# A linear-attention and expert kernel: leaky relu by two ScalarE reads, top merges on ScalarE, a later subtraction, fewer top updates, no loop

## The chip, the cores and the metric

One core of a Trainium2 chip runs the whole program. The metric is device time in microseconds (us). The kernel before was run three times: 2130.54, 2129.3 and 2132.79 us, median 2130.54. One further execution was profiled; all rows below come from it.

## The reference

Three parts run one after the other, all in float32:

```
mag = sqrt(a_re^2 + a_im^2);  a_n = a * min(mag, 0.999) / (mag + 1e-6)     # complex decay
for t in range(768):                                                       # per batch (4) and head (8), 48 x 48 state
    S = a_n[t] * S (complex, per row);  S_re += outer(k[t], v[t]);  y[t] = q[t] @ S_re
x = y as 3072 tokens x 384
p = domain_probs / (sum + 1e-9);  out = sum over 4 experts of p[:, e] * (max(x @ w1[e], 0) @ w2[e])      # 1024 wide
h = out @ w_in (2048 wide);  result = max(0.01 * h, h) @ w_out
```

The last line is the leaky relu of the title.

## The kernel before

**Attention.** The recurrence is done in chunks of 128 steps: 6 chunks (c = 0 to 5) for each of 4 batches, 24 in all (n = 0 to 23), each for all 8 heads. In a chunk the decayed queries Q and keys K are built in 7 doubling levels on VectorE: `products_q` (p0 to p6) and `sum_q` (q0 to q6) multiply and add for Q, `products_k` (r0 to r6) and `sum_k` (a1 to a6) for K; GpSimd prepares the decay products T by `join` (t0 to t6). ScalarE lays Q out for TensorE (`expand`, x1 to x7) and copies the half of K that does not change (`copy_k`, k0 to k6). TensorE makes score blocks, s0 to s7, into the PSUM tile sc, and `merge` on VectorE (m0 to m7) copies the blocks of a level into the score matrix A by a predicated copy. m6 and m7 are the two largest blocks. Then TensorE transposes K (t), forms the output yps from A and from the carried state (y), and forms the chunk's share of the next state (u). The step "y" on ScalarE copies yps into xt (the high part, fp32r), the step "y" on VectorE subtracts it for the low part (line 757), and `state` (s) updates the state. The norm of the decay for the next chunk (n1 to n4, and a, b, c on GpSimd) runs along. Chunk 0 of a batch has no state to read, and chunk 5 has none to pass on, but all levels are computed for both.

**Experts and the last matmuls.** Tokens go in 8 blocks of 384 (G0 to G7). A block has 48 slots j: 32 for the experts (4 times 8), 16 (j = 32 to 47, J1 = 32) for the leaky relu part. In a slot TensorE runs `mlp_in` (9 matmuls into one of two PSUM buffers of hps; float32 is split into a high and a low fp32r part, three products) and `mlp_out` of the slot three before (LAG = 3, 9 matmuls into ops). Between them stand:

- slots 0 to 31: ScalarE's relu writes the high part of hid (line 546), VectorE's `low` (line 848) reads hps once more and writes the low part. `mlp_in` of a slot waits for `low` of two slots before.
- slots 32 to 47: ScalarE copies 0.01 times hps to act_t (line 549); VectorE takes the `max` of hps and act_t (line 824); ScalarE copies that to the high part (`gate_hi`, line 572); VectorE's `low` (line 852), placed two slots later, subtracts. `mlp_in` waits for the `max` of two slots before, `mlp_out` for `low` of its own slot.

At slot 32 the expert sum is combined (line 794), transposed, copied to x2t by ScalarE (line 540) and subtracted by VectorE (line 816). VectorE combines an expert's result also in slots 11, 19 and 27.

**Order.** Each engine has its own queue, written out by hand: the tables `PE_AT`, `ACT_AT`, `DVE_AT` and `POOL_AT` name what an engine does for the attention in which of a chunk's 16 slots; a plus sign means the next chunk. Three chunks run beside a block's 48 slots: a block G is computed while the three chunks of the next one are attended. So `phases` first attends chunks 0 to 2 alone (here the weights are also split into high and low parts, on ScalarE and GpSimd, and stored), then runs G0 with chunks 3 to 5, up to G6 with chunks 21 to 23, and G7 alone. G1 to G4 are two rounds of a hardware loop (`Fori`) with two blocks in each; G0, G5, G6 and G7 are written out. In the loop the semaphore counts to wait for are worked out in registers.

SyncE issues all transfers: weights four slots ahead, inputs of the chunks, the split weights in the first stage and G0.

The engines agree by semaphores: masked counts merges, h_act, h_gate, h_hi and h_lo the steps of the hidden tile, y_hi and y_evd the two steps of yps, k_rdy and k_cpd the K levels, q_rdy and q_prod those of Q.

## Time and profile before

| | |
|---|---|
| runs of the kernel before | 2129.3, 2130.54, 2132.79 us |
| profiled execution, first to last instruction | 2126.1 us |
| TensorE matmul busy | 1790.9 us (84%) |
| VectorE busy | 1668.3 us (78%) |
| ScalarE busy | 704.2 us (33%) |
| GpSimd busy | 898.1 us (42%) |
| mean granted TensorE clock | 0.937 of full speed |

Of the profiled execution only its span is given; what lies before its first and behind its last instruction is not shown. PE is TensorE, PEld its weight load, DVE VectorE, ACT ScalarE, POOL GpSimd. A timeline row gives start and duration in us, the engine, the line of the kernel, the operation, the tile written and those read, and in brackets how long the engine stood idle before and what released it. Two operations in a row on one engine overlap by about 0.1 us in the records.

### The profile page before, as it was taken

Reading aid. Unit: us, or ns where it says so; the run is one execution under the profiler, and the core shown is the slowest. Engines: PE = TensorE matmul, PEld = TensorE weight load, DVE = VectorE, ACT = ScalarE, POOL = GpSimd, SP = SyncE. Lnnn points to the kernel's source line nnn. Section 1 sums busy time; section 2 is a strip of 40 time slices with the busy share of each in tenths; the row PEclk is TensorE's granted clock in tenths of the full one; section 3 lists DMA queues with packets and bytes.
Section 4 is the critical chain, followed back from the end, with each engine's and each line's share of the span. In section 5 each row is a group of like instructions: output and inputs, shape, how many; then the busy total and the mean of one; then the engine's idle time right before and its main releaser. Section 6 shows DMA issues by size and latency. Waiting matters only on the chain.

```text
span 2126.1 us, 33413 instructions
## 1 busy us (share of the span) xinstructions
PE 1790.9 (84%) x11112; PEld 1751.4 (82%) x11112; DVE 1668.3 (78%) x2139; ACT 704.2 (33%) x1314; POOL 898.1 (42%) x999
## 2 busy tenths in 40 slices
PE   1444579888899899898899798898998898999999
PEld 1444579878899798888899798898898898899999
DVE  8998897788886987967976987968977887966223
ACT  2233334243233342333332442333332342323112
POOL 6875764635523524515514435416425335320000
PEclk9566699899999999999999999999999999999999
DMA  2665489775664564554664555654655555545876
GB/s 60 174 200 158 141 272 320 246 237 185 187 197 139 162 202 155 175 166 147 188 193 147 164 185 158 182 168 150 203 182 155 167 176 167 167 159 182 265 223 219
DMA packets 154675, 389.28 MB, mean 183 GB/s; under 512 B 17024, under 2 KB 47744, under 8 KB 152192
## 3 DMA queue, kind: packets, MB, share of 16 engines
q1 hardware_dynamic: 154496, 387.04, 58.2%
q8 instruction: 95, 1.56, 0.3%
q14 instruction: 84, 0.69, 0.1%
HBM read 344.51 MB, written 42.47 MB: 182 GB/s over the span
## 4 chain that ended last, share of the span: by engine, by line
PE 42%; DVE 39%; issue 16%; ACT 1%; DVEq 1%; POOL 1%; DMA 0%; ACTq 0%; SPq 0%; POOLq 0%
PE ops L995 16%; PE hps L981 15%; DVE pk L674 7%; DVE pq L654 6%; DVE pq L655 6%; PE yps L937 5%; DVE pk L673 4%; DVE A L700 3%; PE sc L897 2%; DVE K L686 2%; DVE hid L848 2%; DVE Q L680 2%; PE sc L950 1%; DVE hid L852 1%; PE sc L912 1%
## 5 line engine op out<-in xcount | busy, mean ns | idle before, releaser
L995 PE MATMUL ops<-wb,hid 128*128 128x384 f32 x3456 | 682.4, 342 | 34.6 <-DVE hid L852 33.8
L995 PEld LDWEIGHTS ops<-wb,hid 128*128 128x128 f32 x3456 | 598.8, 190 | 42.0 <-DVE hid L852 26.3
L981 PE MATMUL hps<-xt,wa 128*128 128x384 f32 x2304 | 467.6, 348 | 99.0 <-DVE hid L848 97.3
L981 PEld LDWEIGHTS hps<-xt,wa 128*128 128x128 f32 x2304 | 419.7, 196 | 112.8 <-DVE hid L848 57.3
L897 PE MATMUL sc<-qx,K 128*128 128x128 f32 x2304 | 322.2, 300 | 103.4 <-DVE K L686 98.8
L897 PEld LDWEIGHTS sc<-qx,K 128*128 128x128 f32 x2304 | 317.3, 216 | 109.4 <-issue 88.8
L546 ACT ACTIVATE hid<-hps 128x384 fp32r<-128x384 f32 x256 | 125.8, 492 | 667.4 <-PE hps L981 665.6
L470 ACT ACTIVATE qx<-Q 64x512 f32<-64x512 f32 (+1 forms) x336 | 202.6, 603 | 251.4 <-DVE Q L680 229.3
L981 PE MATMUL hps<-x2t,wa 128*128 128x384 f32 x1152 | 227.3, 344 | 30.9 <-DVE act_t L824 25.3
L981 PEld LDWEIGHTS hps<-x2t,wa 128*128 128x128 f32 x1152 | 205.3, 193 | 40.5 <-DVE act_t L824 18.9
L848 DVE SCALAR_TENSOR_TENSOR hid<-hps,hid 128x384 fp32r<-128x384 f32 x256 | 139.7, 546 | 117.5 <-ACT hid L546 117.4
L216 POOL TENSOR_TENSOR n_sq<-n_mag,n_err 128x512 f32<-128x512 f32 x23 | 31.9, 1387 | 433.3 <-ACT n_err L453 433.3
L674 DVE TENSOR_TENSOR pk<-K,T 128x512 f32<-128x512 f32 x144 | 182.5, 1267 | 0.0
L654 DVE TENSOR_TENSOR pq<-Q,T 128x512 f32<-128x512 f32 x168 | 174.3, 1038 | 0.6
L655 DVE TENSOR_TENSOR pq<-Q,T 128x512 f32<-128x512 f32 x168 | 171.0, 1018 | 0.0
L680 DVE TENSOR_TENSOR Q<-pq 128x512 f32<-128x512 f32 x168 | 159.9, 952 | 11.4 <-ACT qx L470 7.6
L686 DVE TENSOR_TENSOR K<-pk 128x512 f32<-128x512 f32 x144 | 166.2, 1154 | 2.4
L700 DVE COPY_PREDICATED A<-masks,sc 128x512 f32<-128x512 int32 x168 | 149.5, 890 | 15.2 <-PE sc L897 13.9
L757 DVE TENSOR_TENSOR xt<-yps,xt 128x384 fp32r<-128x384 f32 x24 | 13.4, 558 | 174.0 <-ACT xt L521 174.0
L387 POOL TENSOR_TENSOR pt<-T 128x512 f32<-128x512 f32 (+6 forms) x168 | 136.5, 813 | 0.0
L549 ACT ACTIVATE act_t<-hps 128x384 f32<-128x384 f32 x128 | 62.8, 491 | 216.2 <-issue 101.6
L422 POOL TENSOR_TENSOR w_split<-w_raw,w_split 128x768 fp32r<-128x768 f32 x48 | 99.4, 2075 | 74.3 <-ACT w_split L568 74.3
(95 smaller groups left out, 2132.3 us busy)
## 6 DMA issues: line engine op xcount, KB each, us to landing
wa<-split SPq DMA_DIRECT2D x384, 384.0 KB, 3.3
wb<-split SPq DMA_DIRECT2D x384, 384.0 KB, 4.0
split<-w_split SPq DMA_DIRECT2D x48, 768.0 KB, 4.2
ins<-heads_in SPq DMA_DIRECT2D x48, 384.0 KB, 7.6
w_raw<-w SPq DMA_DIRECT2D x64, 192.0 KB, 4.4
vd<-values SPq DMA_DIRECT2D x24, 192.0 KB, 3.7
out<-acc SPq DMA_DIRECT2D x8, 576.0 KB, 3.4
w_raw<-w_in SPq DMA_DIRECT2D x16, 192.0 KB, 4.7
```

The costliest lines, as they stand in the source:

```text
L387: pool.tensor_tensor(u2, second[:, ::-1], Tl[:, 1:3, :, 0], ALU.mult).then_inc(t_step, 1)
L470: act.activation(dst[r, 0:planes, :, hf, :].rearrange("p s a (t m) -> p (s a) t m", m=m), src[r].rearrange("p s (a t) m -> p (s a) t m", a ...
L654: dve.tensor_tensor(tmp[0], q, re(0), ALU.mult).then_inc(q_prod, 1)
L655: dve.tensor_tensor(tmp[1], q[:, ::-1], im(0), ALU.mult).then_inc(q_prod, 1)
L674: dve.tensor_tensor(tmp[3], k[:, ::-1], im(1), ALU.mult).then_inc(k_prod, 1)
L680: dve.tensor_tensor(half(Q[:, c % 2], m, 1), tmp[0], tmp[1], ALU.add).then_inc(q_rdy, 1)
L686: dve.tensor_tensor(half(K[:, l % 2], m, 0), tmp[2], tmp[3], ALU.subtract).then_inc(k_rdy, 1)
L700: dve.copy_predicated(A[:].rearrange("p h (j two m) -> p h j two m", two=2, m=m)[:, :, :, 1, :], masks[:, s - 1].rearrange("p (j m) -> p j ...
L848: dve.scalar_tensor_tensor(h[:, 1], hps[:, j % 2, 0:TB], 0.0, h[:, 0].bitcast(F32), ALU.max, ALU.subtract).then_inc(h_lo, 1)
L897: mm = pe.matmul(sc[:, s % 2, cols], ins[:, c % 2, 1, a] if s == 1 else K[:, s % 2, pl, cols], qx[:, s % 2, pl, a].rearrange("p h t -> p ( ...
L981: mm = pe.matmul(hps[:, j % 2, 0:TB], w[:, a, k], x[:, c, k], start=(k + a + c == 0), stop=(k == KT_ - 1 and a == 1))
L995: mm = pe.matmul(ops[:, t, 0:DM], hid[:, j % RH, a, t * C:(t + 1) * C], wb[:, j % RB, c], start=first and a + c == 0, stop=last and a == 1)
```

## The change

- Leaky relu: ScalarE reads each hps tile twice with a parametric relu of slope 0.01 (`Prelu`), once into the high part of hid and once into act_t. The `max` on VectorE and `gate_hi` on ScalarE are gone. `low` of a leaky slot stands one slot later instead of two, and `mlp_in` waits for ScalarE's second read instead of the `max`.
- Top merges: m6 and m7 are done by ScalarE in slots 10 and 11, as two copies and one copy without a mask, counted by a semaphore of their own (merged).
- Subtraction: the step "y" goes from slot 13 to slot 14 on ScalarE and VectorE; on VectorE p0 and r0 of the next chunk come ahead of it, q0 stays behind it.
- Unread top updates: the level 6 products and sum of Q are left out for chunk 0, those of K and its copy for chunk 5; the semaphores are raised all the same.
- Loop: all blocks are written out.

```diff
 ACT_AT = {0: ["k1"], 1: ["n1"], 2: ["x3", "n2"], 4: ["k2", "x4"], 5: ["k3", "x5"], 6: ["x6"], 7: ["k4"],
-          8: ["x7", "k5"], 10: ["k6"], 12: ["t"], 13: ["+k0", "y", "+x1"], 14: ["+v"], 15: ["s", "+x2"]}
+          8: ["x7", "k5"], 10: ["m6", "k6"], 11: ["m7"], 12: ["t"], 13: ["+k0", "+x1"], 14: ["y", "+v"],
+          15: ["s", "+x2"]}
 DVE_AT = {0: ["p1", "q1", "m0"], 1: ["r1", "a1", "m1"], 2: ["p2", "r2"], 3: ["q2", "m2", "n1"],
           4: ["a2", "p3", "q3", "n2"], 5: ["m3", "r3", "a3", "p4", "q4"], 6: ["n3", "m4", "n4", "r4"],
-          7: ["a4", "p5", "q5", "m5"], 8: ["r5", "a5", "p6", "q6"], 9: ["m6", "r6"], 10: ["a6", "m7"],
-          12: ["+q"], 13: ["y"], 14: ["+p0", "+r0", "+q0"], 15: ["s"]}
+          7: ["a4", "p5", "q5", "m5"], 8: ["r5", "a5", "p6", "q6"], 9: ["r6"], 10: ["a6"],
+          12: ["+q"], 13: ["+p0", "+r0"], 14: ["y", "+q0"], 15: ["s"]}
...
-        def phases(eng, phase):
+        def phases(phase):
 
             phase((0, 0), None)
-            phase((0, 1), (0, 0))
-            with eng.Fori(0, B - 2) as b:
-                phase((b + 1, 0), (b, 1))
-                phase((b + 1, 1), (b + 1, 0))
-            phase((B - 1, 0), (B - 2, 1))
-            phase((B - 1, 1), (B - 1, 0))
+            for g in range(NBLK - 1):
+                phase(((g + 1) // 2, (g + 1) % 2), (g // 2, g % 2))
             phase(None, (B - 1, 1))
...
+                if l == LV - 1 and c[1] == CB - 1:
+                    act.sem_inc(k_cpd, 1)
+                    return
                 act.activation(half(K[:, l % 2], m, 1), half(K[:, (l - 1) % 2], m, 1), ACT.Copy).then_inc(k_cpd, 1)
+
+            def merge(n, s):
+
+                act.wait_ge(sc_done, n * 8 + s + 1)
+                act.wait_ge(y_done, floor(n))
+                act.wait_ge(zeroed, 1)
+                act.wait_ge(masked, n * 6 + 6)
+                m = 1 << (s - 1)
+                src = sc[:, s % 2].rearrange("p (h t) -> p h t", h=H)
+                for j in range(64 // m):
+                    at = 2 * m * j
+                    act.activation(A[at:at + m, :, at + m:at + 2 * m], src[at:at + m, :, j * m:(j + 1) * m],
+                                   ACT.Copy).then_inc(merged, 1)
...
                         else:
                             act.wait_ge(h_lo, G * SL + j - RG + 1)
-                            act.activation(act_t[:, (j - J1) % RG], hps[:, j % 2, 0:TB], ACT.Copy, scale=0.01)\
+                            act.activation(hid[:, j % RH, 0], hps[:, j % 2, 0:TB], ACT.Prelu, alpha=0.01)\
+                                .then_inc(h_leak, 1)
+                            act.activation(act_t[:, (j - J1) % RG], hps[:, j % 2, 0:TB], ACT.Prelu, alpha=0.01)\
                                 .then_inc(h_act, 1)
-                        if j > J1:
-                            gate_hi(G, j - 1)
-                        elif j == 0 and has_before(G):
-                            gate_hi(G - 1, SL - 1)
...
-
-            def gate_hi(G, j):
-                act.wait_ge(h_gate, G * J2 + j - J1 + 3)
-                act.activation(hid[:, j % RH, 0], act_t[:, (j - J1) % RG], ACT.Copy).then_inc(h_hi, 1)
...
+                if l == LV - 1 and c == 0:
+                    dve.sem_inc(q_prod, 2)
+                    return
...
+                    if l == LV - 1 and c == CB - 1:
+                        dve.sem_inc(k_prod, 2)
+                        return
...
+                if l == LV - 1 and c == 0:
+                    dve.sem_inc(q_rdy, 1)
+                    return
...
+                if l == LV - 1 and c == CB - 1:
+                    dve.sem_inc(k_rdy, 1)
+                    return
...
-                    dve.wait_ge(masked, n * 8 + 8)
+                    dve.wait_ge(masked, n * 6 + 6)
+                    dve.wait_ge(merged, n * 3 + 3)
...
-                    if moe and j < 2 and has_before(G):
-                        low(G - 1, SL - 2 + j)
-                    if moe and 0 < j < J1 or moe and j > J1 + 1:
-                        low(G, j - 1 if j < J1 else j - 2)
+                    if moe and j == 0 and has_before(G):
+                        low(G - 1, SL - 1)
+                    if moe and j > 0 and j != J1:
+                        low(G, j - 1)
...
-                    steps = DVE_AT.get(j % SLC, []) if att else []
-                    first = 0 if moe and J1 <= j < J1 + 2 else 1
-                    for what in steps[:first]:
-                        attend(att[0], att[1] * CT + j // SLC, what)
-                    if moe and j >= J1:
-                        dve.wait_ge(h_act, G * SL + j + 1)
-                        dve.tensor_tensor(act_t[:, (j - J1) % RG], hps[:, j % 2, 0:TB], act_t[:, (j - J1) % RG],
-                                          ALU.max).then_inc(h_gate, 1)
-                    for what in steps[first:]:
+                    for what in DVE_AT.get(j % SLC, []) if att else []:
                         attend(att[0], att[1] * CT + j // SLC, what)
                 if att is None:
-                    low(G, SL - 2)
                     low(G, SL - 1)
...
-                    dve.wait_ge(h_hi, G * J2 + j - J1 + 1)
+                    dve.wait_ge(h_leak, G * J2 + j - J1 + 1)
+                    dve.wait_ge(h_act, G * SL + j + 1)
                     dve.tensor_tensor(h[:, 1], act_t[:, (j - J1) % RG], h[:, 0].bitcast(F32), ALU.subtract)\
                         .then_inc(h_lo, 1)
...
+                    if s < 7:
+                        pe.wait_ge(masked, floor(n * 6 + s - 1))
+                    else:
+                        pe.wait_ge(masked, n * 6 + 6)
...
             def transpose_k(n, c):
-                pe.wait_ge(masked, n * 8 + 8)
+                pe.wait_ge(merged, n * 3 + 3)
...
-                pe.wait_ge(masked, n * 8 + 8)
+                pe.wait_ge(masked, n * 6 + 6)
...
                 if j < 2:
-                    pe.wait_ge(h_gate, G * J2 + j + 1)
+                    if has_before(G):
+                        pe.wait_ge(h_act, G * SL + j - 1)
                 elif j < J1:
                     pe.wait_ge(h_lo, floor(G * SL + j - 1))
                 elif j < J1 + 2:
                     pe.wait_ge(x2_rdy, G * 3 + 3)
                     pe.wait_ge(h_lo, G * SL + j - 1)
                 else:
-                    pe.wait_ge(h_gate, floor(G * J2 + j - J1 + 1))
+                    pe.wait_ge(h_act, G * SL + j - 1)
```

All other uses of masked count six merges a chunk instead of eight, and `phases` is called without the engine.

## Rows read from the trace of the kernel before

**Rows 1.** The page: its first line, and the chain that ended last, by engine.
```profile
span 2126.1 us, 33413 instructions
...
PE 42%; DVE 39%; issue 16%; ACT 1%; DVEq 1%; POOL 1%; DMA 0%; ACTq 0%; SPq 0%; POOLq 0%
```

**Rows 2.** Busy time by stretch: length; PE, PEld, DVE, ACT, POOL; clock, DMA, GB/s.
```profile
0.00:260.70 260.70, 104.79 (x539) 99.27 (x540) 232.35 (x217) 81.99 (x132) 183.48 (x197) 0.70 0.51 147
521.80:684.90 163.10, 151.29 (x965) 149.11 (x965) 129.75 (x169) 52.04 (x98) 65.69 (x78) 0.97 0.57 173
684.90:764.20 79.30, 68.06 (x430) 65.15 (x428) 69.94 (x98) 32.19 (x63) 35.17 (x39) 0.98 0.53 169
1418.20:1494.70 76.50, 66.33 (x405) 63.96 (x403) 67.37 (x93) 30.12 (x59) 35.19 (x39) 0.96 0.56 174
1494.70:1658.00 163.30, 150.83 (x964) 148.86 (x964) 129.83 (x169) 52.00 (x98) 65.92 (x78) 0.97 0.56 173
...
1903.30:1966.50 63.20, 61.45 (x403) 60.89 (x402) 45.13 (x80) 24.46 (x49) 0.00 (x0) 1.00 0.61 199
```

**Rows 3.** Groups by line: count, busy us, mean ns, idle before and releasers.
```profile
L824 DVE TENSOR_TENSOR act_t<-hps,act_t 128x384 f32<-128x384 f32 x128 | 70.4, 550 | 61.5 <-ACT act_t L549 61.3
L549 ACT ACTIVATE act_t<-hps 128x384 f32<-128x384 f32 x128 | 62.8, 491 | 216.2 <-issue 101.6 <-DVE hid L852 62.4 <-PE hps L981 52.0
L456 ACT ACT_TABLE_LOAD x1 | 1.3, 1283 | 0.0
```

**Rows 4.** Timeline of VectorE, then TensorE: chunk 10, slots 16 to 27 of G2.
```profile
843.63 1.33 DVE L696 COPY_PREDICATED A<-ident,sc 128x1024 f32<-128x1024 int32 x1 [0.32 <-PE sc L881]
...
852.82 1.65 DVE L794 SCALAR_TENSOR_TENSOR acc<-ops,p_nrm,acc 128x384 f32<-128x384 f32 x3
...
885.90 1.65 DVE L686 TENSOR_TENSOR K<-pk 128x512 f32<-128x512 f32 x1
...
890.89 0.55 DVE L848 SCALAR_TENSOR_TENSOR hid<-hps,hid 128x384 fp32r<-128x384 f32 x1
...
891.49 1.85 PE L981 MATMUL hps<-xt,wa 128*128 128x384 f32 x9 [1.33 <-DVE hid L848]
893.19 1.95 PE L897 MATMUL sc<-qx,K 128*128 128x128 f32 x16
...
896.54 1.72 PE L981 MATMUL hps<-xt,wa 128*128 128x384 f32 x9
```

**Rows 5.** Timeline of VectorE, then TensorE: chunk 11, slots 32 to 43 of G2.
```profile
926.32 1.49 DVE L816 TENSOR_TENSOR x2t<-ops,x2t 128x384 fp32r<-128x384 f32 x3 [0.97 <-ACT x2t L540]
930.30 0.56 DVE L824 TENSOR_TENSOR act_t<-hps,act_t 128x384 f32<-128x384 f32 x1 [2.50 <-ACT act_t L549]
...
932.70 1.30 DVE L696 COPY_PREDICATED A<-ident,sc 128x1024 f32<-128x1024 int32 x1
...
977.49 0.74 DVE L686 TENSOR_TENSOR K<-pk 128x512 f32<-128x512 f32 x1
...
983.91 1.72 PE L981 MATMUL hps<-x2t,wa 128*128 128x384 f32 x9
```

**Rows 6.** Timelines of the first stage: chunk 1 on VectorE; chunk 0's end, GpSimd and VectorE.
```profile
164.89 0.72 DVE L700 COPY_PREDICATED A<-masks,sc 128x512 f32<-128x512 int32 x1
...
174.40 0.56 DVE L757 TENSOR_TENSOR xt<-yps,xt 128x384 fp32r<-128x384 f32 x1 [6.32 <-ACT xt L521]
...
176.67 2.29 DVE L680 TENSOR_TENSOR Q<-pq 128x512 f32<-128x512 f32 x1
...
106.55 0.32 POOL L398 MEMSET K<- 128x256 f32 x1
...
110.46 0.96 DVE L673 TENSOR_TENSOR pk<-K,T 128x512 f32<-128x512 f32 x1
```

**Rows 7.** Timeline of TensorE: slot 10 of G1; the loop's edge behind G2.
```profile
570.50 0.79 PE L981 MATMUL hps<-xt,wa 128*128 128x384 f32 x3 [1.33 <-DVE hid L848]
...
1006.27 0.96 PE L981 MATMUL hps<-xt,wa 128*128 128x384 f32 x4 [1.67 <-issue]
```

More of the change, by code:

```diff
@@ L144, in program @@
         masked = sem("masked")
+        merged = sem("merged")
         kt_done = sem("kt_done")
@@ L155, in program @@
         h_act = sem("h_act")
-        h_gate = sem("h_gate")
-        h_hi = sem("h_hi")
+        h_leak = sem("h_leak")
         h_lo = sem("h_lo")
@@ L247, in load_heads @@
                     sp.wait_ge(gaps[c % 2], 2)
-                sp.wait_ge(masked, floor((n - 2) * 8 + 2))
+                sp.wait_ge(masked, floor((n - 2) * 6 + 2))
                 for par in range(2):
@@ L350, in _ @@
                 load_raw(j)
-            phases(sp, phase)
+            phases(phase)
             sp.wait_ge(stored, 16 * (NBLK + 1))
@@ L440, in _ @@
                 join(0, 0, l)
-            phases(pool, phase)
+            phases(phase)
         @block.scalar
@@ L508, in attend @@
                                    vd[:, c % 2].rearrange("p (h w) -> p h w", w=D), ACT.Copy).then_inc(v_pad, 1)
+                elif what[0] == "m":
+                    merge(n, int(what[1]))
                 elif c == CB - 1 and what in "ts":
@@ L559, in phase @@
                         split_high(piece_at(moe, j))
-                if att is None:
-                    gate_hi(G, SL - 1)
             def split_high(j):
@@ L578, in _ @@
                 attend(0, 0, what)
-            phases(act, phase)
+            phases(phase)
         @block.vector
         def _(dve):
-            dve.sem_inc(h_gate, 2)
             dve.sem_inc(o_free, 3)
@@ L692, in merge @@
                 dve.wait_ge(sc_done, n * 8 + s + 1)
-                dve.wait_ge(masked, floor(n * 8 + s))
+                dve.wait_ge(masked, floor(n * 6 + s))
                 dve.sem_inc(passed, 1)
@@ L864, in _ @@
                 attend(0, 0, what)
-            phases(dve, phase)
+            phases(phase)
         @block.tensor
@@ L888, in scores @@
                 else:
-                    pe.wait_ge(masked, floor(n * 8 + s - 1))
+                    if s < 7:
+                        pe.wait_ge(masked, floor(n * 6 + s - 1))
+                    else:
+                        pe.wait_ge(masked, n * 6 + 6)
                     pe.wait_ge(k_rdy, floor(n * 7 + s - 1))
@@ L915, in output @@
             def output(n, b, c):
-                pe.wait_ge(masked, n * 8 + 8)
+                pe.wait_ge(masked, n * 6 + 6)
+                pe.wait_ge(merged, n * 3 + 3)
                 pe.wait_ge(v_pad, n + 1)
@@ L1033, in phase @@
                         mlp_out(G, SL - LAG + i)
-            phases(pe, phase)
+            phases(phase)
 def kernel(q, k, v, a_re, a_im, moe_domain_probs, moe_w1, moe_w2, moe2_w_in, moe2_w_out):
```

## The prediction, before the change was run

> **What bounds the kernel now.** I read the page first, then the busy time by stretch, then the groups by line, then the timelines of VectorE and TensorE in one chunk of each kind. By the page the span is 2126.1 us, and the chain that ended last lies about equally on TensorE and VectorE [rows 1], so neither engine is the bound throughout. By stretch [rows 2]: the first 260.7 us have no expert work, and VectorE is busy for 232 us of them, TensorE for 105. From block G1 on, two thirds of a block (slots 0 to 31, the experts) take 163 us with TensorE at 151; the last third (slots 32 to 47, the leaky relu) takes 79.3 us in G1 (chunk 2 of a batch runs beside it) and 76.5 in G4 (chunk 5), with TensorE at only 66 to 68 and VectorE at 67 to 70. The last third of G6, beside which nothing of a next chunk is prepared, takes 63.2 us with TensorE at 61.5: that is about the floor of such a third, so each of the six others loses some 13 us to VectorE.
>
> In the expert slots the loss has one place. VectorE works without a break from the first merge of a chunk (843.63) to the subtraction `low` of slot 8 (890.89), because that step's list is longer than TensorE's; TensorE waits for `low` three times there, last at 891.49 (1.33 us) [rows 4]. After that it is TensorE that is followed, up to the next chunk's first merge, which itself waited 0.32 us for TensorE (843.63). In the leaky relu slots VectorE has the same list and one `max` more per slot, and two of TensorE's waits hang on it: the next-but-one `mlp_in` waits for the `max` of its buffer, `mlp_out` for `low`. There VectorE first stands for 2.50 us until ScalarE has scaled the first tile (930.30), and then trails to the K sum of level 5 at 977.49 [rows 5].
>
> **The change, part by part.** The sum is made against the profiled execution (span 2126.1 us); its own device time outside the span is not shown, the median of the runs (2130.5) is 4.4 us above the span, and I add that at the end.
>
> *Leaky relu, blocks G0 to G5.* Removed: 128 `max` on VectorE at 550 ns [rows 3]; they follow each other at some 0.47 us since their ends overlap the next start. ScalarE's scaled copy (491 ns) and the copy behind it become two reads of the same buffer; ScalarE works for 30 to 32 us of 76 to 79 there [rows 2], so they cost nothing while it has that idle time. Without that cover each would be 0.49 us between an `mlp_in` and the next-but-one. Without the `max`, VectorE's list in slots 32 to 40 is that of slots 16 to 24 less the three combines. Those slots took 43.92 us from the first merge to the end of the level 5 K sum (843.63 to 887.55), the combines 1.65 of it [rows 4], which leaves 42.3. It can begin right after the x2t subtraction (end 927.81): two products and a Q sum, 1.9 us as in the same chunk now (from the end of the first `max`, 930.8, to the merge at 932.70), then the merge at 929.7. So the K sum ends near 972.0 instead of 978.23 [rows 5]. From there TensorE needs the last scores and one `mlp_out` before `mlp_in` of slot 43: 3.35 us by 893.19 to 896.54 [rows 4], since `mlp_in` of slot 42, which stands behind a `max` now, is done by then. Slot 43 begins at 975.4 instead of 983.91 [rows 5]: 8.5 us. After it nothing held TensorE before, and nothing new does: `low` of slot 40 falls due near 975.5 and its `mlp_out` is reached at 977. Six thirds (G0 to G5) give 51 us. G6 has 63.2 minus 61.5 to give at most; I take 1.5. G7 has no attention beside it and no gap of this kind: 0.
>
> Bounds of the 8.5: below, 5, if VectorE alone comes 6.2 us earlier and one more of its products falls beside GpSimd's work, where a sum of 0.74 us (977.49) takes 1.65 (885.90) and up to 2.29 (176.67) [rows 4 to 6]; above, the 13.3 that G4 lies over G6. I take the middle one, because its template ran with the same GpSimd work.
>
> The rows have ScalarE's read of a 128x384 PSUM tile at 491 ns and VectorE's `max` at 550 [rows 3]. The Trainium skill says the reverse (ScalarE: Activation LUTs, Rules for kernel authors: relu and max belong on VectorE, which it puts at up to three times ScalarE's speed per element in bf16). By that rule a leaky read on ScalarE would be the dearer one and the term would shrink by what it costs there; by the f32 rows the term stands.
>
> *Stage without experts (three chunks).* A chunk's end there is VectorE's own: the last merge (164.89, 0.72 us) releases the transposes, then VectorE waits 6.32 us for yps and ScalarE's copy (174.40), then runs p0, r0 and q0 [rows 6]. Off its path go both top merges (0.6 each as followed: 1.2 us), and p0 and r0 (174.96 to 176.67: 1.7) move into that wait. The sum of q0 took 2.29 where a sum alone takes 0.7; whether it escapes GpSimd is open: half of 1.6. Chunks 1 and 2 gain 3.7 each. Chunk 0 also drops the level 6 Q products and sum, 3.3 us (887.55 to 890.89 [rows 4]), but the K product of the next chunk waits for GpSimd's memset of K, which ended at 106.87 with the product at 110.46 [rows 6]: 3.6 at most. Together 11.0 us; 5.1 if only p0 and r0 count, 17 if nothing clips.
>
> *Top merges and xt subtraction beside the experts.* The merges stand in slots 9 and 10, behind the last `low` that TensorE waited for, and the yps stage in slots 12 to 15 is TensorE's: 0. If that cover went, the merges would be worth 0.7 us each. On ScalarE they are three copies in slots where it stood idle; what is queued behind them, the K copy of level 6, is needed two slots later. Copying the next chunk's products ahead of the xt subtraction lets the state update wait for one `mlp_in` more, still ahead of its readers in the next slot.
>
> *Unread top updates.* The level 6 Q update goes for chunk 0 of a batch, which stands in slots 0 to 15 of G1, G3 and G5. It precedes `low` of slot 8, so the third TensorE wait goes: 1.33 us at 570.50 [rows 7], in each of the three: 4.0. The level 6 K update of chunk 5 stands behind the last wait: 0.
>
> *Order of `low`.* It now follows in the next slot in both parts, so at a block's start one `low` (0.55 [rows 4]) stands ahead of the first merge, in a wait, rather than behind it: 6 x 0.5 = 3.0.
>
> *Loop written out.* The looped G1 and the unlooped G5 agree, 163.10 and 163.30 us [rows 2], so waits on register values cost nothing and more code costs nothing. The loop's edge shows as 1.67 us on TensorE [rows 7], once: 1.7.
>
> Sum: 51 + 1.5 + 11.0 + 4.0 + 3.0 + 1.7 = 72.2 us. Span 2053.9; time 2058.
>
> **Rivals.**
> (a) *VectorE stays the bound* in the leaky relu: the tighter list meets GpSimd more, each third gives 5, and the first stage 5.1. For it: sums there already go from 0.74 to 1.65 us. Against: the template contains that. 30 + 1.5 + 5.1 + 4 = 41: 2090 us.
> (b) *TensorE alone remains*: each third falls to the floor of G6, 13.3 x 6 = 80, and the first stage gives 17: 80 + 1.5 + 17 + 9 = 107, 2023 us. Against: the K sum of level 5 is still due late.
> (c) *Activation tables are switched.* The trace has two loads, both within the first microseconds, the second before the first square root with 1283 ns [rows 3], and none later. If the parametric relu is not in the loaded set, each third needs some four switches around the square root of its third slot; 6 x 4 x 1.28 = 31 us if all lie open: up to 2089. For it: nothing in the trace; all functions used so far run without a switch. By the Trainium skill (ScalarE: Activation LUTs, What ACT_TABLE_LOAD costs) a switch is about 2.66 us with its drain, twice the row.
> (d) *ScalarE becomes the pace-maker*, and it gets slower. A buffer of hps is now free only after ScalarE's second read; `mlp_in` two slots on waits for that, and the K and Q copies that VectorE needs are queued behind it. At 0.49 us a read this is covered. If the new function took longer and all 7 x 32 reads lay on TensorE's path, it would pay back the 72 us at 0.81 us a read; at double, 0.98 us, the loss is 7 x 32 x 0.49 = 110, less 72: 2168 us. Against: all rows of ScalarE go by size, not by function.
>
> **How the numbers follow.** Forecast 0.79, (a) 0.08, (b) 0.05, (c) 0.03, (d) 0.05. The time is the forecast's, 2058. The range takes in its bounds, not all at one end together, and most of (a) and (c): 2034 to 2089. A measurement of this kernel can tell about 0.2% (4 us) from no change. Faster: all but (d), 0.95; of (d) 0.02 falls near its break-even (same) and 0.03 beyond it (slower).
>
> **What would show it.** Right, if in the changed profile the last thirds of G1 to G5 take 68 to 71 us, their expert slots stay within 3 us of 163 (less the 1.3 in G1, G3, G5), the first `mlp_in` begins about 10 us earlier, ScalarE shows two table loads and 256 leaky reads near 0.49 us, and no wait of 1.7 us is left at the former loop's edge. Wrong, if the thirds stay above 75, if TensorE waits for ScalarE's second read there, or if VectorE's busy time per third does not fall by the `max` and it still has no gap.

## The result, and the profile after

The changed kernel takes 2081.32 us (median of 4 runs, 2078.52 to 2082.07) against 2131.22 us of the kernel before (4 runs beside them): ratio 0.977, interval 0.9754 to 0.9785, 49.9 us faster. The forecast was 2058 with a range of 2034 to 2089, 72 us faster by its sum. The profiled spans lie 45.9 us apart (2126.1 and 2080.2); what follows is told in these spans.

The page of the kernel after begins (compare [rows 1]):

```profile
span 2080.2 us, 31308 instructions
...
PE 1783.4 (86%) x11112; PEld 1756.3 (84%) x11112; DVE 1587.5 (76%) x1939; ACT 717.5 (34%) x1382; POOL 891.9 (43%) x999
```

VectorE has 81 us less to do than before (1668.3), ScalarE 13 more. The table takes each stage from ScalarE's first read of an hps tile in it to the first such read of the next stage.

| stage | before | after | gain | forecast |
|---|---|---|---|---|
| without experts | 260.7 | 250.5 | 10.2 | 11.0 |
| G0, slots 0 to 31 | 178.2 | 181.0 | -2.8 | 0 |
| leaky thirds of G0 to G5, loop edge in G2's | 82.9, 79.3, 78.4, 79.3, 76.5, 79.3 | 76.8, 75.1, 71.4, 75.2, 71.4, 75.4 | 30.4 | 51 + 1.7 |
| leaky third of G6 | 63.2 | 60.9 | 2.3 | 1.5 |
| slots 0 to 15 of G1, G3, G5, loop edge in G3's too | 76.1, 78.1, 76.2 | 74.5, 74.6, 74.6 | 6.7 | 4.0 + 1.5 |
| slots 0 to 15 of G2, G4, G6 | 78.6, 78.6, 78.7 | 78.7, 78.7, 78.7 | -0.2 | 1.5 |
| slots 16 to 31 of G1 to G6, G7 | 682.0 | 682.6 | -0.6 | 0 |

So most of the miss is in one row: the thirds gave 30.4 us and not 52.7. The busy time by stretch of the kernel after (length; PE, PEld, DVE, ACT, POOL; clock, DMA, GB/s), to be read against [rows 2]:

```profile
0.00:250.50 250.50, 104.07 (x543) 98.28 (x544) 230.35 (x207) 86.14 (x141) 187.40 (x197) 0.68 0.52 149
508.30:669.90 161.60, 149.47 (x964) 147.78 (x965) 126.25 (x164) 53.87 (x104) 64.49 (x78) 0.98 0.57 175
669.90:745.00 75.10, 67.19 (x430) 66.28 (x428) 62.05 (x78) 31.93 (x67) 34.29 (x39) 0.95 0.57 178
1385.30:1456.70 71.40, 63.49 (x405) 62.62 (x403) 57.62 (x71) 29.19 (x61) 33.39 (x39) 0.95 0.60 186
1859.70:1920.70 61.00, 61.00 (x403) 61.00 (x402) 33.31 (x57) 24.49 (x52) 0.00 (x0) 1.00 0.62 205
```

VectorE is lighter by 8 to 10 us a third (62.05 where it had 69.94, 57.62 where it had 67.37), TensorE still has 8 us a third in which it does nothing, and its granted clock there fell from 0.98 and 0.96 to 0.95. In G6 TensorE has no gap any more. The groups by line that answer to [rows 3]:

```profile
L564 ACT ACTIVATE hid<-hps 128x384 fp32r<-128x384 f32 x128 | 62.5, 489 | 235.0 <-issue 183.6 <-PE hps L997 51.3
L566 ACT ACTIVATE act_t<-hps 128x384 f32<-128x384 f32 x128 | 62.4, 487 | 0.0
L858 DVE SCALAR_TENSOR_TENSOR hid<-hps,hid 128x384 fp32r<-128x384 f32 x256 | 139.9, 546 | 134.6 <-ACT hid L561 134.6
L863 DVE TENSOR_TENSOR hid<-act_t,hid 128x384 fp32r<-128x384 f32 x128 | 86.9, 683 | 80.6 <-ACT act_t L566 80.6
```

The leaky reads cost 489 and 487 ns, as a copy did (491), and no table load was added: there are two, as before. In these rows, `low` of an expert slot (L858) takes 546 ns, `low` of a leaky slot (L863) 683. The timeline of G2's third after the change, VectorE, then GpSimd, then TensorE, stands for five of the six (compare [rows 5]):

```profile
907.42 1.49 DVE L835 TENSOR_TENSOR x2t<-ops,x2t 128x384 fp32r<-128x384 f32 x3 [1.07 <-ACT x2t L555]
...
910.75 1.36 DVE L714 COPY_PREDICATED A<-ident,sc 128x1024 f32<-128x1024 int32 x1
...
938.40 0.68 DVE L685 TENSOR_TENSOR pk<-K,T 128x512 f32<-128x512 f32 x1
939.00 1.78 DVE L686 TENSOR_TENSOR pk<-K,T 128x512 f32<-128x512 f32 x1
940.70 1.65 DVE L863 TENSOR_TENSOR hid<-act_t,hid 128x384 fp32r<-128x384 f32 x1
942.27 1.75 DVE L704 TENSOR_TENSOR K<-pk 128x512 f32<-128x512 f32 x1
...
949.39 1.24 DVE L863 TENSOR_TENSOR hid<-act_t,hid 128x384 fp32r<-128x384 f32 x1
950.55 1.75 DVE L685 TENSOR_TENSOR pk<-K,T 128x512 f32<-128x512 f32 x1
...
953.36 1.09 DVE L704 TENSOR_TENSOR K<-pk 128x512 f32<-128x512 f32 x1
...
938.56 1.66 POOL L224 TENSOR_TENSOR n_sq<-n_sq,n_rec 128x512 f32<-128x512 f32 x1 [5.03 <-DVE n_sq L625]
940.30 1.62 POOL L226 TENSOR_TENSOR n_num<-n_num,n_sq 128x512 f32<-128x512 f32 x1
...
944.28 2.02 PE L911 MATMUL sc<-qx,K 128*128 128x128 f32 x16 [1.66 <-DVE K L704]
...
954.71 3.75 PE L911 MATMUL sc<-qx,K 128*128 128x128 f32 x16 [5.27 <-ACTq L487]
958.11 1.98 PE L1011 MATMUL ops<-wb,hid 128*128 128x384 f32 x9
959.93 1.72 PE L997 MATMUL hps<-x2t,wa 128*128 128x384 f32 x9
```

The first merge comes 1.84 us after the x2t subtraction (end 908.91), as forecast. From there VectorE is busy without a break up to the K sum of level 5, which ends at 954.45: 43.7 us and not 42.3 (it was 45.5 before). TensorE's waits, which before were spread over the slots, are now mainly one wait of 5.27 us in front of s7, behind shorter ones of 0.99 and 1.66 (5.25 to 6.4 in the six thirds; the profile names a semaphore of ScalarE here, but the K sum ends just before it, and in G1, G3 and G5 that sum itself is named). Then s7 takes 3.75 us instead of 1.95, and `mlp_in` of slot 43 starts 5.5 us after the K sum instead of 3.35. Two of the `low`s in this chain take 1.65 and 1.24 us where others take 0.55. They did so before the change too, as VectorE's timeline of G2's third before shows:

```profile
964.48 1.61 DVE L852 TENSOR_TENSOR hid<-act_t,hid 128x384 fp32r<-128x384 f32 x1
...
973.15 1.23 DVE L852 TENSOR_TENSOR hid<-act_t,hid 128x384 fp32r<-128x384 f32 x1
```

The busy time by stretch of the place around s7, after the change, has the clock:

```profile
947.80:951.50 3.70, 1.63 (x10) 1.31 (x8) 3.70 (x4) 2.52 (x5) 3.62 (x3) 1.00 0.28 75
951.50:954.70 3.20, 0.00 (x0) 0.02 (x1) 3.17 (x4) 1.48 (x5) 2.98 (x4) 0.52 0.43 159
954.70:958.50 3.80, 3.79 (x17) 3.80 (x18) 3.77 (x5) 0.00 (x0) 3.50 (x5) 0.50 0.00 0
```

While TensorE stood idle, its granted clock went from 1.00 to 0.5 (1.2 GHz), and it stayed there through s7.

From this, two theories for the missing 22 us: the order and the clock on TensorE at the end of the chain, and GpSimd's work beside VectorE, which makes the chain itself long (once GpSimd has started at 938.56, VectorE's 0.7 us operations are stretched to 1.1 to 1.78). The rivals: the parts of the change stand in each other's way, or ScalarE's second read holds the thirds.

### The profile page after: what moved, and what is told of

Its sections match the earlier page's. It is cut to its first block and busy times, and to the rows that moved or that the text cites. A ratio compares the mean times of both kernels' runs of the same rounds, so it can differ in the third digit from the quotient of the medians.

```text
span 2080.2 us, 31308 instructions
## 1 busy us (share of the span) xinstructions
PE 1783.4 (86%) x11112; PEld 1756.3 (84%) x11112; DVE 1587.5 (76%) x1939; ACT 717.5 (34%) x1382; POOL 891.9 (43%) x999
## 5 line engine op out<-in xcount | busy, mean ns | idle before, releaser
L997 PE MATMUL hps<-xt,wa 128*128 128x384 f32 x2304 | 467.6, 348 | 89.7 <-DVE hid L858 89.7
L911 PE MATMUL sc<-qx,K 128*128 128x128 f32 x2304 | 340.5, 311 | 147.9 <-DVE K L704 119.4
L911 PEld LDWEIGHTS sc<-qx,K 128*128 128x128 f32 x2304 | 332.6, 225 | 157.6 <-issue 147.0
L561 ACT ACTIVATE hid<-hps 128x384 fp32r<-128x384 f32 x256 | 125.7, 491 | 696.5 <-PE hps L997 694.9
L858 DVE SCALAR_TENSOR_TENSOR hid<-hps,hid 128x384 fp32r<-128x384 f32 x256 | 139.9, 546 | 134.6 <-ACT hid L561 134.6
L997 PE MATMUL hps<-x2t,wa 128*128 128x384 f32 x1152 | 217.5, 335 | 5.6 <-issue 5.4
L686 DVE TENSOR_TENSOR pk<-K,T 128x512 f32<-128x512 f32 x140 | 191.6, 1368 | 0.0
L704 DVE TENSOR_TENSOR K<-pk 128x512 f32<-128x512 f32 x140 | 171.3, 1224 | 2.7
L664 DVE TENSOR_TENSOR pq<-Q,T 128x512 f32<-128x512 f32 x164 | 169.5, 1033 | 0.0
L663 DVE TENSOR_TENSOR pq<-Q,T 128x512 f32<-128x512 f32 x164 | 164.0, 1000 | 0.5
L695 DVE TENSOR_TENSOR Q<-pq 128x512 f32<-128x512 f32 x164 | 153.6, 937 | 12.3 <-ACT qx L467 8.4
L863 DVE TENSOR_TENSOR hid<-act_t,hid 128x384 fp32r<-128x384 f32 x128 | 86.9, 683 | 80.6 <-ACT act_t L566 80.6
L564 ACT ACTIVATE hid<-hps 128x384 fp32r<-128x384 f32 x128 | 62.5, 489 | 235.0 <-issue 183.6
L685 DVE TENSOR_TENSOR pk<-K,T 128x512 f32<-128x512 f32 x140 | 129.3, 923 | 2.3 <-POOL K L395 2.2
L384 POOL TENSOR_TENSOR pt<-T 128x512 f32<-128x512 f32 (+6 forms) x168 | 129.5, 771 | 0.0
```

The source lines that it names most:

```text
L384: pool.tensor_tensor(u2, second[:, ::-1], Tl[:, 1:3, :, 0], ALU.mult).then_inc(t_step, 1)
L663: dve.tensor_tensor(tmp[0], q, re(0), ALU.mult).then_inc(q_prod, 1)
L664: dve.tensor_tensor(tmp[1], q[:, ::-1], im(0), ALU.mult).then_inc(q_prod, 1)
L685: dve.tensor_tensor(tmp[2], k, re(1), ALU.mult).then_inc(k_prod, 1)
L686: dve.tensor_tensor(tmp[3], k[:, ::-1], im(1), ALU.mult).then_inc(k_prod, 1)
L695: dve.tensor_tensor(half(Q[:, c % 2], m, 1), tmp[0], tmp[1], ALU.add).then_inc(q_rdy, 1)
```

## The experiments

**The parts alone.** First run: the kernel before with the leaky relu of the change, and the loop written out.

```diff
-  act.activation(act_t[:, (j - J1) % RG], hps[:, j % 2, 0:TB], ACT.Copy, scale=0.01)
+  act.activation(hid[:, j % RH, 0], hps[:, j % 2, 0:TB], ACT.Prelu, alpha=0.01)
+  act.activation(act_t[:, (j - J1) % RG], hps[:, j % 2, 0:TB], ACT.Prelu, alpha=0.01)
...
-  dve.tensor_tensor(act_t[:, (j - J1) % RG], hps[:, j % 2, 0:TB], act_t[:, (j - J1) % RG], ALU.max)
```

> Before with two parts of the change: leaky relu as two ScalarE reads of PSUM, and the loop written out; top score blocks, xt subtraction and top updates stay as before. Theory A (in the kernel after, each third with leaky relu gave 4 to 5 us and not 8.5, because the end of the score chain of a third and TensorE's lowered clock hold it): the thirds of G0 to G5 give 28.5 us, G6's 2.3, the loop's edge 1.9, together 32.7, so 2131.2 - 32.7 = 2098.5, range 2094 to 2103. Theory B (the edits eat one another's gain: the top blocks on ScalarE sit in the same thirds in which ScalarE now has two reads, and alone the leaky relu gives its 8.5 per third): 2131.2 - 51 - 1.5 - 1.9 = 2076.8, range 2070 to 2085.

Measured 2097.82 us, ratio 0.9852 (0.983 to 0.9874): theory A. The six thirds add up to 446.7 us against 445.3 in the kernel after, so the leaky relu alone brings the thirds to where they are, and the other parts neither help nor hurt there.

Second run: the kernel after with the leaky relu of before (the same diff reversed; the loop stays written out).

> After with the leaky relu as before (Copy with scale, VectorE's maximum, ScalarE's copy), all other parts of the change kept. Theory A (the parts add up as the ledger of the stages puts them): the stage without experts gives 10.2 us, first chunks without top updates 6.7, the loop's edge 1.9 and the rest nothing, together 18.8, so 2131.2 - 18.8 = 2112.4, range 2108 to 2117. Theory B (in the thirds the top blocks on ScalarE help or hurt by themselves): with a help of 1.6 us per third (2 copies of the blocks off VectorE for 6 thirds) 2103; with a hurt of the same size 2122.

Measured 2119.03 us, ratio 0.9948 (0.9929 to 0.9967): between A and the harmful B. The stage without experts starts the experts at 251.0, as in A. But with the old leaky relu the thirds of G1, G3 and G5 take 81.0, 80.6 and 80.8 us where before had 79.3. So the parts don't add up: by the ratios 31.5 us for the one and 11.1 for the other (the loop's edge, 3.8 by the account below, is in both), but 49.9 together. From the first merge to the K sum those thirds take 45.5 us, as before, so the loss lies elsewhere; why they get longer was not tried further.

**ScalarE's second read.** The kernel after with a third read in each leaky slot. The expectation speaks of a buffer that nobody reads; in the run the added read writes act_t, and the read behind it, which waits for it, writes the same values there once more.

```diff
   act.activation(act_t[:, (j - J1) % RG], hps[:, j % 2, 0:TB], ACT.Prelu, alpha=0.01)\
+      .then_inc(h_third, 1)
+  act.wait_ge(h_third, G * J2 + j - J1 + 1)
+  act.activation(act_t[:, (j - J1) % RG], hps[:, j % 2, 0:TB], ACT.Prelu, alpha=0.01)\
       .then_inc(h_act, 1)
```

> After with one more ScalarE read of PSUM in each slot with leaky relu (the parametric relu into a buffer that nobody reads, and ScalarE waits for its end), 128 reads of 0.49 us in all. Nothing of the computation changes. Theory A (VectorE's and GpSimd's chain and then TensorE set the thirds, ScalarE has slack): within 4 us of 2081. Theory B (ScalarE is the pace-maker of the thirds, the rival of the prediction that ended slower): each third gets up to 16 x 0.49 = 7.8 us longer, G0 to G6 with 54 us in all, 2120 to 2136.

Measured 2087.87 us (2086.16 to 2090.79), 6.6 us over the kernel after, for 128 more reads of 0.49 us, 63 us of work. A little outside A, and far from B: about a tenth of the added work is seen. ScalarE is not the pace-maker.

**The clock.** Matmuls that nobody needs keep TensorE busy in the wait before s7.

```diff
+  if moe and j == J1 + 10:
+      for _ in range(36):
+          pe.matmul(yps[:, DM:512], ident[:], ident[:], start=True, stop=True)
```

> After with 36 matmuls of ident by ident into unused columns of yps, in front of the last score step s7 of each third with leaky relu, so that TensorE is not idle in its longest wait there (5.3 to 6.4 us). Nothing of the computation changes. Theory A (the wait lowers the granted clock, and with it s7 takes 3.75 us in place of 1.95 and the matmuls behind it 0.25 more): about 2 us less per third of G0 to G5, 12 in all, so 2069, range 2064 to 2074. Theory B (s7 waits for the end of the chain whatever the clock, and the clock falls for another reason): 2081, within 2. Theory C (the added matmuls themselves are late: s7's operands are there before they end): up to 2 us more per third, 2081 to 2093.

Measured 2090.7 us (2090.12 to 2092.25): by the time, C. But the timeline of TensorE in G2 shows both A and C:

```profile
948.93 8.20 PE L1038 MATMUL yps<-ident 128*128 128x128 f32 x72
956.97 1.95 PE L911 MATMUL sc<-qx,K 128*128 128x128 f32 x16
...
960.33 1.72 PE L997 MATMUL hps<-x2t,wa 128*128 128x384 f32 x9
```

The 36 matmuls last 8.2 us and s7 comes late, but it takes 1.95 us, and `mlp_in` follows 3.36 us behind its start. In G6, which had no wait to fill, the 8 us are all lost (69.0 us for the third), and that is nearly the whole loss: the other thirds stay within 0.7 us of the kernel after. So again with 22 of them, and none in G6:

> After with 22 matmuls of ident by ident in front of s7 in the thirds with leaky relu, not in G6's, which has no such wait. (36 of them took 8.0 us and made s7 some 2.8 us late, but s7 then took 1.95 us in place of 3.75.) 22 take 8.0 / 36 x 22 = 4.9 us and end before s7's operands are there. Nothing of the computation changes. Theory A (the idle TensorE is what lowers the clock): s7 takes 1.95 again and the next mlp_in starts 3.4 us behind s7's start and not 5.2 to 6.2, 2 to 2.5 us per third, six thirds 13.5, so 2068, range 2063 to 2072. Theory B (the clock falls for something else and the 36 matmuls kept it up by being late): 2081, within 3.

Measured 2069.64 us (2067.22 to 2071.32), 11.7 us less than the kernel after: theory A. The timeline of TensorE, and the stretch of s7:

```profile
944.77 5.07 PE L1038 MATMUL yps<-ident 128*128 128x128 f32 x44
950.24 2.02 PE L911 MATMUL sc<-qx,K 128*128 128x128 f32 x16 [0.39 <-ACTq L487]
...
953.66 1.72 PE L997 MATMUL hps<-x2t,wa 128*128 128x384 f32 x9
```

```profile
950.20:954.00 3.80, 3.76 (x27) 3.79 (x28) 3.77 (x5) 0.00 (x0) 3.50 (x5) 1.00 0.00 0
```

The K sum ends 43.7 us after the first merge as in the kernel after; what went is the clock of 0.5 (s7 takes 2.02 us), and with it 1.8 to 3.0 us in each of the thirds of G1 to G5 (69.6 for 71.4, 72.4 for 75.2).

**The order on TensorE.** In the leaky slots s7 goes one slot later, behind the next `mlp_out` and `mlp_in`.

```diff
+PE_LEAKY = {**PE_AT, 10: [], 11: ["s7"]}
...
+  steps = PE_LEAKY if moe and j >= J1 else PE_AT
```

> After with the last score step s7 one slot later on TensorE in the thirds with leaky relu: mlp_out of slot 39 and mlp_in of slot 43 now stand ahead of it. Theory A (TensorE has work at hand and the fixed order keeps it waiting for 5.3 us): the two pieces, 1.7 us each, go into the wait, and the clock stays up, 3.4 + 2 = 5.4 us per third, six thirds 32, so 2049, range 2045 to 2056. Theory B (VectorE's list holds the third: the mlp_out behind s7 waits for low of slot 40, which is ready at 958.4 in G2 and was reached at 961.5): 3.1 us per third, 19 in all, 2062, range 2057 to 2067. Theory C (later top merges make the transposes and the output late): 2081 or more.

Measured 2064.91 us (2063.66 to 2065.94): theory B. TensorE's timeline names what comes next:

```profile
950.58 2.02 PE L912 MATMUL sc<-qx,K 128*128 128x128 f32 x16 [0.58 <-ACTq L488]
954.38 1.80 PE L1012 MATMUL ops<-wb,hid 128*128 128x384 f32 x9 [1.78 <-DVE hid L864]
```

The wait for s7 is gone, and with it the lowered clock (s7 takes 2.02 us), but `mlp_out` now waits for `low`, which VectorE has behind its long list.

**GpSimd beside VectorE.** GpSimd's last normalisation step and its joins start when VectorE has done n4. In the leaky thirds n3 and n4 are put behind the K sum of level 5, so that GpSimd's work falls behind the chain:

```diff
+DVE_LEAKY = {**DVE_AT, 6: ["m4", "r4"], 8: ["r5", "a5", "n3", "n4", "p6", "q6"], 12: [], 13: ["+q", "+p0", "+r0"]}
+POOL_LEAKY = {**POOL_AT, 9: ["t2", "+z", "t3"], 14: []}
```

> After with two steps of the next chunk's normalisation (n3, n4) moved on VectorE from slot 6 to behind the level 5 K sum in slot 8, in the thirds with leaky relu alone; GpSimd's last normalisation step and its joins, which wait for n4, run behind that sum then and not beside VectorE's products (the Q start of the next chunk goes to slot 13, GpSimd's memset of K ahead of its join 3). Theory A (GpSimd's work beside it stretches some 12 of VectorE's operations between 938.6 and 954.5 in G2 from 0.7 to up to 1.75 us, and this holds the third): the K sum of level 5 ends 8 to 10 us earlier after the first merge, 34 to 36 us in place of 43.7, and each third gives 6 to 9 us until TensorE alone remains: 2081 - 45 = 2036, range 2025 to 2048. Theory B (the stretched operations only move, to products of the next chunk that are as urgent): the K sum earlier, the next chunk's stretch longer by as much, 2076 to 2086. Theory C (VectorE was not stretched by GpSimd): the K sum 1.5 us earlier (n3 and n4 behind it), 2072 to 2076.

Measured 2039.84 us (2039.38 to 2043.9), 41.5 us less than the kernel after: theory A. VectorE, GpSimd and TensorE in G2's third:

```profile
935.51 0.69 DVE L706 TENSOR_TENSOR K<-pk 128x512 f32<-128x512 f32 x1
...
938.12 1.78 DVE L666 TENSOR_TENSOR pq<-Q,T 128x512 f32<-128x512 f32 x1
...
941.51 6.08 DVE L866 TENSOR_TENSOR hid<-act_t,hid 128x384 fp32r<-128x384 f32 x4
...
937.69 1.67 POOL L226 TENSOR_TENSOR n_sq<-n_sq,n_rec 128x512 f32<-128x512 f32 x1 [12.24 <-DVE n_sq L627]
...
939.28 1.95 PE L914 MATMUL sc<-qx,K 128*128 128x128 f32 x16
```

The K sum ends 33.5 us after the first merge (902.66 to 936.20) in place of 43.7, with 0.69 us where it had 1.09; s7 waits for nothing. The stretched operations now are four `low`s of 1.5 us each, for which TensorE does not wait. The thirds take 67.5 (G1, G3, G5) and 62.2 us (G2, G4), the latter 1.3 over G6's; only G0's, where GpSimd also splits weights, got longer, 79.2 for 76.8; TensorE has a wait of 9.0 us for split weights there.

With s7 late as well:

> The last two together: s7 one slot later on TensorE and n3, n4 behind the level 5 K sum on VectorE. If the K sum is early (theory A of the one before), TensorE no longer waits for s7 and a later s7 gives nothing more: within 4 us of the one before. If VectorE still ends late, the two gains add up in part, and this is the fastest of the four, 2030 to 2060.

Measured 2044.29 us (2038.94 to 2045.79), 4.5 above the run before it, with overlapping intervals: once VectorE is early, the order on TensorE gives nothing.

The same order in all slots that have experts or leaky relu beside them:

> After with n3 and n4 behind the level 5 K sum in all chunks beside experts and leaky relu, not in the thirds with leaky relu alone (which gave 2039.8). Theory A (GpSimd's stretch holds the expert slots too: VectorE has no gap from the first merge to low of slot 8 there, and TensorE waits for low three times, in G2's first sixteen slots up to some 5 us in all): 2 to 5 us less in each of the 13 chunks beside experts, 2040 - 26 to 2040 - 60, so 2005, range 1980 to 2014. Theory B (beside experts TensorE alone sets the time): 2040, within 4.

Measured 1977.22 us (1977.14 to 1980.11, 5 runs), ratio 0.9292 to before (0.9279 to 0.9306): theory A, and below its range. It is the fastest version of this study, 104 us under the kernel after. By stretch, G1's expert slots, G4's third and G5's expert slots, and from the list of TensorE's waits (us in total, times, longest):

```profile
514.60:664.50 149.90, 145.81 (x964) 144.71 (x965) 118.03 (x164) 53.59 (x103) 59.76 (x78) 1.00 0.61 188
1320.70:1382.80 62.10, 61.11 (x404) 60.82 (x403) 56.30 (x71) 29.36 (x61) 32.57 (x39) 1.00 0.70 214
1382.80:1532.80 150.00, 145.93 (x965) 144.83 (x965) 118.12 (x164) 53.66 (x104) 60.67 (x79) 1.00 0.60 188
```

```profile
PE hps L1000 <- DVE hid L861: 32.6, 26, 3.8
PE ops L1014 <- DMA wb<-split: 30.4, 11, 9.0
```

G1's expert slots fall from 161.6 to 149.9 us. The waits for `low`, 89.7 us in the kernel after, are 32.6. New are waits for weights, the longest in G0, where GpSimd still splits weights and these stand behind its late joins in its queue: G0 takes 262.4 us in place of 257.8. Keeping the old order in G0 alone was not tried.

Last, the same move without the change, on the kernel before (with the loop written out):

> Before with the loop written out and n3, n4 behind the level 5 K sum in the thirds with leaky relu; VectorE's maximum, the copies around it and all else as before. Theory A (GpSimd's stretch, not the maximum, costs most in a third: the K sum of level 5 then ends some 10 us earlier, 35 to 37 us after the first merge in place of 45.5): 6 to 10 us per third, 36 to 60 in all with 1.9 for the loop's edge, so 2082, range 2070 to 2094, as much as the whole change gave. Theory B (with the maximum the waits between ScalarE, VectorE and TensorE hold the third whatever GpSimd does): 2118 to 2130.

Measured 2108.38 us, ratio 0.9899 (0.988 to 0.9917): neither theory. The K sum does end 36.2 us after the first merge instead of 45.5, but the thirds of G1 to G5 gain only 3.6 to 4.0 us (without the loop's edge). The timelines of TensorE and VectorE in G2's third:

```profile
974.54 1.82 PE L994 MATMUL ops<-wb,hid 128*128 128x384 f32 x9 [2.79 <-DVE hid L851]
...
972.78 1.61 DVE L851 TENSOR_TENSOR hid<-act_t,hid 128x384 fp32r<-128x384 f32 x1
...
974.94 0.54 DVE L823 TENSOR_TENSOR act_t<-hps,act_t 128x384 f32<-128x384 f32 x1
```

With the `max` in its list VectorE comes to `low` so late that GpSimd's stretch of it is paid by TensorE. So the change alone gives 50 us, GpSimd's work moved in the thirds alone 21 (with the loop written out, which is in both numbers), and the two together 90 (2129.5 to 2039.8), more than their sum.

**The smaller terms.** The xt subtraction back ahead of p0 and r0 (ScalarE's step "y" goes back to slot 13 as well, which is not shown):

```diff
-          12: ["+q"], 13: ["+p0", "+r0"], 14: ["y", "+q0"], 15: ["s"]}
+          12: ["+q"], 13: ["y"], 14: ["+p0", "+r0", "+q0"], 15: ["s"]}
```

> After with the xt subtraction (and ScalarE's copy it needs) back ahead of the next chunk's products p0 and r0, as before. Theory A (the prediction's term: in the stage without experts p0 and r0, 1.7 us together, run in VectorE's wait for yps, and half of the stretch of q0's sum, 0.8, goes; beside the experts nothing): three chunk ends, 5.1 to 7.5 us more, 2086.4 to 2088.8, and the first block 5 to 7.5 us later than 250.5. Theory B (the 10 us of that stage came from the top merges and the updates left out): within 2 of 2081 and the first block at 250 to 252.

Measured 2092.32 us (2086.08 to 2094.79). The first block starts at 258.4, 7.9 us later than in the kernel after. Eight other runs of this study have the same first stage as the kernel after, and their first block starts at 250.4 to 252.3, so the term is 6.1 to 7.9 us: theory A for the stage. VectorE has its old wait again, in front of the products, as in [rows 6]:

```profile
172.41 0.56 DVE L776 TENSOR_TENSOR xt<-yps,xt 128x384 fp32r<-128x384 f32 x1 [7.32 <-ACT xt L536]
...
174.71 2.28 DVE L695 TENSOR_TENSOR Q<-pq 128x512 f32<-128x512 f32 x1
```

where the kernel after has 2.74 us and a sum of 0.74. That the time lies above A's is not the stage: slots 16 to 31 of G1 and G2 took 88.7 and 89.3 us in the profiled execution, for 87.1 and 87.2.

The unread top updates computed again (the five early returns taken out):

> After with the unread top updates computed again (level 6 of Q in the first chunk of a batch, level 6 of K in the last). Theory A (the prediction's term: TensorE waits once more for low of slot 8 in the first sixteen slots of G1, G3 and G5, 1.3 us each, and up to 3.3 us in the first chunk of the stage without experts; the K update is hidden): 4 to 7.3 us more, 2085.3 to 2088.6. Theory B (they are hidden behind TensorE): within 2 of 2081. Theory C (the K update delays the lows of the thirds of G0, G2 and G4 as well, 1 to 2 us each): 2089 to 2095.

Measured 2087.82 us (2084.65 to 2092.64), theory A: slots 0 to 15 of G1, G3 and G5 take 76.2 us each, 1.6 to 1.7 more, 4.9 in all. The first block starts at 251.9, within the 250.4 to 252.3 of the other runs: in the stage without experts nothing is seen of the top updates. TensorE's third wait is there again as in [rows 7]:

```profile
557.57 1.82 PE L982 MATMUL hps<-xt,wa 128*128 128x384 f32 x9 [1.33 <-DVE hid L843]
```

## Why the prediction was right, and where it was off

The time lies in the range, but the forecast's own term for the thirds did not come: 2081 is 23 us from 2058 and 9 from rival (a)'s 2090, and the range reached so far up because it took in most of (a) and (c).

- *Leaky relu, the forecast's mechanism:* right. The `max` leaves VectorE's list, the first merge comes 1.84 us behind the x2t subtraction (forecast 1.9; before, 927.81 to 932.70, 4.9), ScalarE's second read is covered (third read: 6.6 us for 63 us of work), no table is switched.
- *Leaky relu, the size:* the term "8.5" a third measured 3.9 to 5.1 in G1 to G5, in three of them below its lower bound of 5 (6.1 in G0; 28.5 us for the six without the loop's edge, against 51). This one term is 22.5 of the 26 us that the spans miss of the forecast. Two of its figures were off. "42.3" from the first merge to the K sum was 43.7: the template was taken from expert slots, where `low` reads hps and is not stretched beside GpSimd; in the leaky slots it reads act_t and hid, and two of them took 1.65 and 1.24 us, 1.8 us over two of 0.55 (not tried by itself). "3.35" from the K sum to the next `mlp_in` was 5.5: it was taken from slots in which TensorE had worked right up to s7; here it had stood idle, and s7 ran at half the clock (22 filler matmuls give back 11.7 us). Together 1.4 + 2.1 = 3.5 us a third in G2, and 8.5 - 3.5 = 5.0; that third gave 5.1 without the loop's edge: 3.05 by the earlier merge, 1.8 by the shorter chain (45.5 to 43.7), 0.2 behind the K sum.
- *"After it nothing held TensorE before, and nothing new does":* right for what follows slot 43, but it overlooked that waits spread over the slots before would gather into one.
- *Rival (a), VectorE stays the bound:* it gave 5 a third and 2090, and for the thirds this is nearly what came, in part by its mechanism (VectorE has no gap, GpSimd's stretch: 1.4 of G2's 3.5) and in part by another (the clock: 2.1). Its chance of 0.08 was too low. The sentence that dismissed it, "the template contains that", was short by those 1.4 us. It also hid that the stretch is itself the bound: some 9 us of the 43.7, since GpSimd's move took away 10.2, of which n3 and n4 make 1.5.
- *G0* was costed at nothing and got 2.8 us longer in slots 0 to 31. Six runs that differ from the kernel after only behind these slots took 176.5 to 180.9 us for them, against 181.0 after and 178.2 before, so the 2.8 is no more than the spread.
- *Stage without experts:* 10.2 of 11.0; the subtraction's place makes 6.1 to 7.9 of it. Its first chunk was held by GpSimd's memset of K as feared: that wait is 2.22 us on VectorE.
- *Loop's edge:* 3.8 for 1.7. It stands in two rows: 1.9 in G2's third (78.4 against G4's 76.5) and 1.9 in slots 0 to 15 of G3, 78.1 before where G1 and G5 have 76.1 and 76.2. With the loop written out and those slots as before they take 76.4 (the leaky relu alone) and 76.2 (GpSimd's move on the kernel before).
- *Top updates:* 4.9 by their own experiment for 4.0, and 4.8 by the table without the loop's edge. *Order of `low`:* 0 for 3.0; slots 0 to 15 of G2, G4 and G6 did not change, and in the other three the top updates account for the gain, so that `low` was hidden behind the merge too. *Top merges beside experts:* nothing in slots 16 to 31, as forecast.
- *What would show it* named 68 to 71 us for the thirds of G1 to G5 as right and over 75 as wrong: two stand at 71.4, three at 75.1 to 75.4. By that sign the term was nearer to wrong than to right; the mechanism held with about half its size.

## What to carry to other kernels

When a list on one engine is the bound, split its time into the work and the stretch by a neighbour before costing a cut: here some 9 of 43.7 us were GpSimd's, and once the cut was made, which gave 50 us, moving the two small steps that release GpSimd gave 104 more. Neither stands for itself: in the thirds the move gave 41.5 us on top of the cut and at most 21 without it. A template from another stage carries over only if its operands lie in the same memories and its engines come to the place in the same state, busy or idle. And when several short waits become one long wait, look at the clock of what follows it.

## What the runs showed of the hardware

VectorE's 128x512 operations that read two SBUF tiles take 0.68 us alone; while GpSimd runs a tensor operation most of them take longer, 1.1 to 1.78 us in the timeline above. Those with a PSUM operand do not change. In VectorE's timeline of chunk 10 of the kernel after, the chunk of [rows 4], both stand side by side:

```profile
854.97 1.76 DVE L686 TENSOR_TENSOR pk<-K,T 128x512 f32<-128x512 f32 x1
856.65 0.54 DVE L858 SCALAR_TENSOR_TENSOR hid<-hps,hid 128x384 fp32r<-128x384 f32 x1
...
858.35 1.78 DVE L663 TENSOR_TENSOR pq<-Q,T 128x512 f32<-128x512 f32 x1
```

In the kernel after, GpSimd ran a tensor operation from 854.53 to 861.27 there without a gap of more than 0.1 us. Of the 256 `low`s that read hps the longest took 0.61 us; of the 128 that read act_t 14 took over 1 us. The Trainium skill has this rule (SBUF — State Buffer, "Who interferes with whom"): a VectorE instruction with two SBUF inputs contends with a GpSimd instruction that reads SBUF, one with at most one SBUF input does not, outside VectorE's 2-port modes. The trace agrees, by the numbers just given. Letting `low` of the leaky slots read hps was not tried.

A wait of 5.27 us on TensorE cost more than itself: the granted clock was 0.52 in the last 3.2 us of it and 0.50 in the 3.8 us behind, s7 took 3.75 us for 1.95. With 22 matmuls in the wait it stayed at 1.00.
